# Two-stage gated network behind linear attention: another order of the first batch's blocks on every engine

**Profile.** How to read it: one execution, slowest core, us unless ns; L and a number is a source line. 1 busy time by engine, 2 the same in 40 slices (tenths; PEclk the granted TensorE clock), 3 DMA queues, 4 the chain that set the end, 5 groups by cost and what they waited for, 6 DMA issues and landing times.

```text
span 950.6 us, 14717 instructions
## 1 busy us (share of the span) xinstructions
PE 924.3 (97%) x5972; PEld 862.2 (91%) x5972; DVE 605.2 (64%) x953; ACT 379.9 (40%) x579; POOL 364.0 (38%) x237
## 2 busy tenths in 40 slices
PE   5989899999999999999999998999999999999998
PEld 4789799899999998999999997999999989999987
DVE  6577665657747656576356697866667676666660
ACT  5652432434524434344124244533434343434331
POOL 5785644445436344464304232322132222232220
PEclk9999999999999999999999999999999999999999
DMA  8624515125052151340412302020202020200001
GB/s 285 202 75 147 165 37 192 39 72 196 12 160 96 34 186 48 80 138 12 134 51 94 110 13 73 12 73 24 82 24 72 23 72 23 79 28 16 30 23 55
DMA packets 51203, 78.10 MB, mean 82 GB/s; under 512 B 4417, under 2 KB 23105, under 8 KB 50241
## 3 DMA queue, kind: packets, MB, share of 16 engines
q1 hardware_dynamic: 46528, 67.74, 22.2%
q10 hardware_dynamic: 4608, 9.44, 2.7%
HBM read 57.23 MB, written 18.89 MB: 80 GB/s over the span
## 4 chain that ended last, share of the span: by engine, by line
PE 82%; DVE 9%; DMA 3%; POOL 2%; issue 2%; ACT 1%; SPq 0%; ACTq 0%; DVEq 0%; POOLq 0%
PE psum L450 47%; PE psum L442 28%; PE psum L527 3%; PE psum L612 2%; DMA plain_arena<-in_kT 1%; PE psum L511 1%; PE psum L562 1%; DVE plain_arena L1352 1%; DMA x_dram<-plain_arena 1%; DVE plain_arena L1321 1%; DVE plain_arena L1428 1%; DVE split_arena L1410 1%; POOL split_arena L1667 0%; DVE split_arena L1581 0%; DVE plain_arena L1426 0%
## 5 line engine op out<-in xcount | busy, mean ns | idle before, releaser
L450 PE MATMUL psum<-split_arena 128*128 128x288 f32 x4032 | 561.7, 297 | 9.9 <-ACT plain_arena L896 4.1
L450 PEld LDWEIGHTS psum<-split_arena 128*128 128x128 f32 x4032 | 546.9, 189 | 18.1 <-ACT plain_arena L896 4.8
L442 PE MATMUL psum<-split_arena 128*128 128x512 f32 x1248 | 298.2, 393 | 2.8 <-DVE split_arena L1581 2.6
L442 PEld LDWEIGHTS psum<-split_arena 128*128 128x128 f32 x1248 | 231.9, 189 | 49.7 <-DVE split_arena L1581 3.5
L1756 POOL TENSOR_TENSOR plain_arena<-plain_arena 128x576 f32<-128x576 f32 x64 | 107.7, 1683 | 281.3 <-ACT plain_arena L972 281.3
L1431 DVE SCALAR_TENSOR_TENSOR plain_arena<-plain_arena 128x576 f32<-128x576 f32 x64 | 96.2, 1503 | 2.3
L1426 DVE TENSOR_SCALAR plain_arena<-plain_arena 128x576 f32<-128x576 f32 x64 | 36.0, 563 | 90.5 <-ACT plain_arena L966 90.5
L1689 POOL TENSOR_TENSOR plain_arena<-plain_arena 128x576 f32<-128x576 f32 x32 | 46.5, 1453 | 111.1 <-DVE plain_arena L1365 111.1
L966 ACT ACTIVATE plain_arena<-psum 128x576 f32<-128x576 f32 x64 | 41.6, 650 | 105.6 <-PE psum L450 74.6
L972 ACT ACTIVATE plain_arena<-plain_arena 128x576 f32<-128x576 f32 x64 | 43.7, 683 | 42.9 <-DVE split_arena L1581 39.8
L1581 DVE TENSOR_TENSOR split_arena<-plain_arena,split_arena 128x576 fp32r<-128x576 f32 x64 | 53.2, 832 | 10.7 <-ACT split_arena L978 9.7
(11 more groups left out here) (94 smaller groups left out, 820.4 us busy)
## 6 DMA issues: line engine op xcount, KB each, us to landing
x_dram<-plain_arena ACTq DMA_DIRECT2D x32, 288.0 KB, 2.1
plain_arena<-x_dram SPq DMA_DIRECT2D x8, 1152.0 KB, 5.8
out_rows<-plain_arena SPq DMA_DIRECT2D x36, 256.0 KB, 2.0
plain_arena<-in_kT SPq DMA_DIRECT2D x7, 1152.0 KB, 9.1
plain_arena<-in_q SPq DMA_DIRECT2D x7, 1024.0 KB, 5.7
plain_arena<-in_k SPq DMA_DIRECT2D x7, 1024.0 KB, 5.8
plain_arena<-in_v SPq DMA_DIRECT2D x28, 256.0 KB, 3.1
plain_arena<-in_w_out SPq DMA_DIRECT2D x6, 512.0 KB, 4.1
```

What stands on the lines that cost most here:

```text
L442: mm = e.matmul(out, stat[s], mov[m], start=first and n == 0, stop=last and n == 2, skip_group_check=True)
L450: mm = e.matmul(out[:, h, 0:NH], stat[s], mov[m][:, h * NH:(h + 1) * NH], start=first and n == 0, stop=last and n == 2, skip_group_check=True)
```

**Starting point.**

| | before |
|---|---|
| median of three runs (range) | 953.12 us (949.26 to 953.64) |
| the profiled execution, time | 952.57 us |
| its span | 950.6 us |
| TensorE matmul busy | 924.3 us, 97% |
| VectorE, ScalarE, GpSimd busy | 64%, 40%, 38% |

**Reference program.**

```python
q_s = softmax(q, axis=head_dim); k_s = softmax(k, axis=seq)      # 8 batches, 8 heads, 576 tokens, 64 wide
kv = einsum('bhsd,bhse->bhde', k_s, v)
x = einsum('bhsd,bhde->bhse', q_s, kv)                           # then token-major, 8 x 576 x 512
h = gelu_tanh(x @ w_in); u, v = split(h)                         # w_in 512 x 1024
v_n = (v - mean(v)) / sqrt(var(v) + 1e-6) * g_ln
gated = u * (einsum('ts,bsd->btd', w_sg, v_n) + b_sg)
x = x + gated @ w_out                                            # end of the first network
h = relu(x @ w_in2)
h = h * sigmoid(depthwise_conv3(h, conv_w))
out = h @ w_out2
```

**Modification.** The sync engine loads batch 0's k ahead of v, asks for k of batch 1 (turned) before q, and stores and spreads batch 1's k maxima before the v loads. The other engines take the same instructions in another order; no instruction is added or taken away. The load of batch 1's turned k waits for the last turning of the blocks' tails (`k0_tail_turned`) where it waited for that of the main parts. On GpSimd, k's first subtraction of batch 1 moves behind the second inverse deviation.

```diff
@@ -302,7 +302,7 @@
             def load_kT(b):
 
                 if b == 1:
-                    e.wait_ge(k0_turned, DT)
+                    e.wait_ge(k0_tail_turned, DT)
                 else:
                     e.wait_ge(k_neg, negs(b - 1))
                 if isinstance(b, int) and b == 2:
@@ -330,28 +330,48 @@
                 e.dma_start(place, src).then_inc(arrived, 16)
 
 
-            for d in range(DT):
+            def load_first_k(d):
                 e.dma_start(k_view[:, d, :], kT[0, d * P:(d + 1) * P, :]).then_inc(kT_first_in[d], 16)
+
+            def load_first_q(d):
                 e.dma_start(qs_first[:, d, :, :], q_first[d].rearrange("p (j c) -> p j c", j=NJ)).then_inc(q_first_in[d], 16)
+
+            def load_first_v(d):
                 e.dma_start(vs_first[:, :, d, 0:P], v_first[d].rearrange("p (j c) -> p j c", j=NJ)).then_inc(v_first_in[d], 16)
-                load_w(W_IN[0][d], w_in_raw[0][d])
-            for d in range(DT):
-                load_w(W_IN[1][d], w_in_raw[1][d])
+
+            load_first_k(0)
+            load_first_q(0)
+            load_first_k(1)
+            load_first_v(0)
+            load_first_q(1)
+            load_w(W_IN[0][0], w_in_raw[0][0])
+            load_first_k(2)
+            load_first_v(1)
+            load_first_q(2)
+            load_first_k(3)
+            load_first_v(2)
+            load_first_q(3)
+            load_w(W_IN[1][0], w_in_raw[1][0])
+            load_w(W_IN[0][1], w_in_raw[0][1])
+            load_first_v(3)
+            load_w(W_IN[1][1], w_in_raw[1][1])
+            for half, d in ((0, 2), (1, 2), (1, 3), (0, 3)):
+                load_w(W_IN[half][d], w_in_raw[half][d])
             load_w(W_SG[2], w_sg_raw[2])
             load_w(W_SG[0], w_sg_raw[0])
+            load_kT(1)
             load_q(1)
             e.wait_ge(w_lo, 2)
             load_w(W_SG[1], w_sg_raw[1])
-            load_kT(1)
             load_k(1)
             e.dma_start(gcol, g_ln).then_inc(consts_in, 16)
             e.dma_start(conv, conv_w).then_inc(consts_in, 16)
             e.wait_ge(w_sg_lo[2], 1)
             e.dma_start(bsg, b_sg.partition_broadcast(P)).then_inc(consts_in, 16)
+            spread_kmax(1)
             load_v(1, 0)
             load_v(1, 1)
             load_v(1, NJ - 1)
-            spread_kmax(1)
             for n in range(len(W_OUT)):
                 load_w(W_OUT[n], w_out_raw[n])
 
@@ -663,20 +683,20 @@
                 turn_first_k(1)
                 turn_first_q(0)
                 turn_first_k_tail(1)
+                turn_first_k(2)
                 kv_first_block(1)
-                turn_first_k(2)
                 x_first(0)
+                turn_first_q(1)
                 turn_first_k_tail(2)
-                turn_first_q(1)
                 turn_first_k(3)
                 kv_first_block(2)
                 turn_first_q(2)
                 x_first(1)
                 v_part(0, 0, [0])
                 turn_first_k_tail(3)
+                turn_first_q(3)
                 kv_first_block(3)
                 x_first(2)
-                turn_first_q(3)
                 v_part(0, 0, [1])
                 x_first(3)
                 v_part(0, 0, [2])
@@ -992,34 +1012,34 @@
                 copy_first_k(0)
                 exp_first_q(0)
                 exp_first_k(1)
+                hi_w(0, 0)
+                exp_first_q(1)
+                copy_first_k(1)
                 hi_first_kv(0)
-                hi_w(0, 0)
-                copy_first_k(1)
-                exp_first_q(1)
+                exp_first_k(2)
                 hi_first_q(0)
-                exp_first_k(2)
-                hi_w(0, 1)
+                copy_first_k(2)
                 exp_first_q(2)
                 hi_first_kv(1)
-                copy_first_k(2)
                 exp_first_k(3)
                 hi_x(0, 0)
                 hi_first_q(1)
-                hi_w(0, 2)
+                hi_w(1, 0)
                 exp_first_q(3)
+                hi_w(0, 1)
+                hi_w(1, 1)
                 hi_first_kv(2)
                 hi_first_q(2)
                 copy_first_k(3)
                 hi_x(0, 1)
-                hi_w(0, 3)
+                hi_w(0, 2)
+                hi_w(1, 2)
+                hi_first_q(3)
+                hi_w(1, 3)
                 hi_first_kv(3)
                 hi_x(0, 2)
-                hi_first_q(3)
-                hi_w(1, 0)
-                hi_w(1, 1)
+                hi_w(0, 3)
                 hi_x(0, 3)
-                hi_w(1, 2)
-                hi_w(1, 3)
                 hi_late(W_SG, w_sg_raw, w_sg_hi[2], 2)
                 hi_late(W_SG, w_sg_raw, w_sg_hi[0], 0)
 
@@ -1437,39 +1457,39 @@
                 max_first_q(0)
                 copy_first_k_tail(0)
                 max_first_k(1)
+                max_first_q(1)
                 sum_first_q(0)
                 inverse_first_kv(0)
-                max_first_q(1)
+                max_first_k(2)
+                sum_first_q(1)
                 lo_first_kv(0)
+                max_first_q(2)
                 copy_first_k_tail(1)
-                max_first_k(2)
-                max_first_q(2)
-                sum_first_q(1)
+                max_first_k(3)
                 lo_first_q(0)
                 inverse_first_kv(1)
-                max_first_k(3)
+                max_first_q(3)
                 lo_first_kv(1)
-                max_first_q(3)
+                sum_first_q(2)
                 copy_first_k_tail(2)
-                sum_first_q(2)
                 lo_first_q(1)
+                lo_x(0, 0)
                 inverse_first_kv(2)
-                lo_x(0, 0)
+                sum_first_q(3)
                 lo_first_kv(2)
-                sum_first_q(3)
+                lo_first_q(2)
                 copy_first_k_tail(3)
-                lo_first_q(2)
                 lo_x(0, 1)
                 inverse_first_kv(3)
+                lo_first_q(3)
                 lo_first_kv(3)
                 lo_x(0, 2)
-                lo_first_q(3)
                 lo_x(0, 3)
+                max_k(1, 0)
+                max_k(1, 1)
                 max_q(1, 0)
                 max_q(1, 1)
                 max_q(1, 2)
-                max_k(1, 0)
-                max_k(1, 1)
 
             def body(m, a, n):
 
@@ -1691,23 +1711,25 @@
             def first_attention():
 
                 sub_first_q(0)
+                sub_first_q(1)
                 scale_first_q(0)
-                sub_first_q(1)
+                scale_first_q(1)
+                sub_first_q(2)
                 lo_w(0, 0)
-                sub_first_q(2)
-                scale_first_q(1)
                 sub_first_q(3)
+                scale_first_q(2)
+                lo_w(1, 0)
+                lo_w(1, 1)
+                scale_first_q(3)
                 lo_w(0, 1)
-                scale_first_q(2)
                 lo_w(0, 2)
-                scale_first_q(3)
+                lo_w(1, 2)
+                lo_w(1, 3)
                 lo_w(0, 3)
-                for d in range(DT):
-                    lo_w(1, d)
                 lo_w_sg(2)
                 lo_w_sg(0)
+                lo_w_sg(1)
                 sub_q(1, 0)
-                lo_w_sg(1)
                 sub_q(1, 1)
                 sub_q(1, 2)
 
@@ -1718,11 +1740,14 @@
                     for u in range(NU):
                         scale_q(a, u)
                 inverse_deviation(m, 0)
+                inverse_deviation(m, 1)
                 if start:
                     sub_k(a, 0)
-                inverse_deviation(m, 1)
-                lo_vn(m, 0)
-                inverse_deviation(m, 2)
+                    inverse_deviation(m, 2)
+                    lo_vn(m, 0)
+                else:
+                    lo_vn(m, 0)
+                    inverse_deviation(m, 2)
                 lo_vn(m, 1)
                 lo_vn(m, 2)
                 if start:
```

**Estimate beforehand.** The prediction took TensorE, busy for 97% of the span, to bound the kernel. Its terms, 4 + 3 + 1.6 + 0.5 - 2, made about 7 us off 953.1 us: forecast 946.0 us, range 941.0 to 950.5 us.

**Outcome.** Run time stayed within half a per cent, down by 0.34%.

| | before | changed |
|---|---|---|
| median of 20 runs (range) | 953.71 us (947.97 to 955.96) | 950.41 us (945.45 to 951.88) |
| ratio, 95% interval | | 0.9966 (0.9952 to 0.998) |
| the profiled execution, time | 952.57 us | 950.96 us |
| its span | 950.6 us | 949.0 us |

A forecast was written before the change was run, and what follows sets the result against it.

The forecast's parts named there:

- First stage: Up to the value projection's second part: earlier reduction of k's second block and reordered VectorE start it about 4 us earlier.
- Second stage: From k's first subtraction on GpSimd to TensorE's 24 matmuls: 3 us of wait and 1.6 us of clock gained.
- The earlier maxima: Before k's first subtraction on GpSimd: asking for maxima before v loads cuts its 2.50 us wait, counted within the 3 us.
- Third stage: Around TensorE's 2.13 us store-related wait before 103.41 us: not shortened, and about 2 us of the gain given back.
- way to the other side: Batch 1's earlier loads and ScalarE's new order delay last blocks 3 us; store waits lowering the clock cost 4 more: 955 us.

**Why the prediction was right in one stage and wrong in the next.**

**The outcome and its main cause.** The change made the kernel faster by 0.34% (950.41 against 953.71 us), about half of what was forecast (7 us, to 946.0 us, range 941.0 to 950.5 us). The cause of the gain is the earlier first stage: in the traces the u half of the projection starts 2.94 us earlier. The cause of the missing half is one of the change's own parts, the new order on GpSimd: k's first subtraction of batch 1 behind the second inverse deviation, and the third inverse deviation ahead of the first low part of the normalised v. With these two taken back and all else of the change kept the kernel took 946.1 us, ratio 0.9935 (0.9919 to 0.9951) against the 0.9966 (0.9952 to 0.998) of the whole change. This part costs about 0.3%, some 3 us (4.3 us by the two medians, which were taken beside different runs of the kernel before). That 946.1 us is the forecast figure is chance: that kernel lacks the part from which the forecast drew its largest gain.

**First stage, said to gain about 4 us through an earlier second block of k and a fuller VectorE: right in direction, its size partly luck.** The second part of the value projection starts at 32.29 us, before at 36.07 us, 3.78 us earlier. With the changed loads alone it was 3.15 us, with the changed orders alone 2.7 us. Of the 3.78 us, 1.2 us is a group of six matmuls that no longer falls into a stretch at half clock (1.53 instead of 2.76 us). The prediction counted this as won by the change; but in an execution of the kernel before with nothing changed up to this point (only the order on GpSimd after 50 us was new) the group took 1.54 us and the second part started at 34.58 us. Against that trace the change gains 2.3 us. What was left out of the sum is that 0.84 us is gone again at once: ScalarE waits 4.01 us for the last chunk of the spatial weights where it waited 2.12 us, and TensorE starts the u half only 2.94 us early. The chunk now stands behind two large loads of batch 1; that this place is the cause is not shown, since the wait was 2.93 us in the execution just named, with the loads of before, and 2.16 us with the changed loads alone.

**Second stage, said to gain 3 us of wait and 1.6 us of clock because the second inverse deviation would no longer stand behind the subtraction: wrong, and this is the step that failed.** TensorE's wait there went from 3.08 to 3.44 us, and the 24 matmuls after it from 4.96 to 6.13 us. The prediction took the second inverse deviation, which waited behind the subtraction, for the only thing that held the chain. VectorE was held by the subtraction itself at the same time: its step on 64x1 elements took 1.65 us before, and 1.85 us after, against 0.15 us in the kernels where the subtraction ran elsewhere, and wherever it was held it ended within 0.02 us of the subtraction's end. With the new order on GpSimd alone in the kernel before, where the maxima come late, the time did not change measurably (953.4 us, ratio 1.0012, 0.9997 to 1.0028) although the inverse deviation went ahead: the same step took 2.13 us, and from the second moments group to the split there were 7.91 us instead of 6.97 us. With the changed loads, which bring the maxima early, the old place lets the subtraction run beside the second moments group (where a step of 0.16 us takes 1.34 to 1.37 us), and it is over before the third; the new place puts it beside the third, from which split, GELU and TensorE hang. With the subtraction put behind all low parts of v the kernel took 947.1 us, ratio 0.9946 (0.993 to 0.9962). In the kernels where the subtraction missed the third group the chain from the second group to the split is 5.25 us long, in the changed one 7.62 us. Of the 2.37 us, 1.70 us are the held step. The rest is one instruction of the normalisation (3.11 against 2.43 us, 0.54 us when nothing holds it), which in every kernel ends 0.3 us after the first low part of v on GpSimd; the low part came later against VectorE because the third inverse deviation had been put ahead of it. No run takes that exchange back by itself, so its share of the 3 us is read from the traces only.

The Trainium skill, page "SBUF — State Buffer", section "SBUF: two separate sides", says that VectorE and GpSimd share one pair of ports under an exclusive lock, and that a VectorE operation with two inputs in SBUF is held until the end of a GpSimd instruction that reads SBUF and started first. The trace agrees: the held step adds two columns in SBUF, and 50.40 + 1.85 us is 52.25 us where the subtraction ends at 49.84 + 2.39, 52.23 us. The statistics just ahead of it, with one input, took 0.68 us beside the same subtraction, as long as in the kernels where the subtraction ran elsewhere.

**The earlier maxima: right in what they free, wrong in where.** That the maxima be asked for before the v loads was counted in the same 3 us, as a shorter wait in front of the subtraction. What it does is to bring the subtraction beside the second moments group. With the changed loads alone the subtraction starts at 47.96 instead of 53.66 us, TensorE waits 1.34 us at the place of the 3.08 us, the clock stays up (24 matmuls in 3.45 us), and the kernel took 949.0 us, ratio 0.9967 (0.9952 to 0.9982), as much as the whole change.

**Third stage, said to give back 2 us by the stores and the busy GpSimd: oversized.** The lead over the kernel before went from 2.60 us at 65 us over 2.90 us at 95 us to 2.01 us after the wait for the store, so about 0.6 us in all. In the kernel with the old order on GpSimd it went from 5.4 to 5.2 us. The store wait was 2.13 us before, 3.03 us in the changed kernel and 2.36 us in that one.

**The sum.** In the two traces: 3.78 us, less 0.84 us for the weights' chunk, plus 0.62 us inside the u half (0.98 us less of matmul time and small waits, 0.36 us more of wait before the spatial unit; a lead of 3.56 us there), less 0.96 us at half clock, less 0.59 us up to the end of the store wait: 2.0 us, of which 1.6 us are left at the end of the span. The medians of 20 runs say 3.3 us. Runs of one kernel differ by some us, and the shorter ones had the higher mean clock (0.996 in the run of 945.5 us, 0.991 in that of 951.9 us); which stretches fell to half clock in a run without a trace is not known. The prediction's way to the other side does not add up: 3 us and 4 us on top of 946 us are 953 us, not 955 us, and neither cost appeared in that size.

**What to carry to other kernels.**

Where a small VectorE step takes some ten times its usual duration, look at what GpSimd runs at that moment and whether both end together; then ask of a moved GpSimd instruction not only what it waits for and what stands behind it, but beside which VectorE steps it will run. Removing the wait in front of an instruction, when the instruction also blocks its neighbour, can make the reorder worthless; undoing each part of a bundle of edits by itself finds the part that eats the others' gain. Two edits that shorten the same stretch are not simply added up: up to the u half loads alone and orders alone each brought 2 to 3 us, both together 2.3 to 4.2 us. And before a gain at one place is read from two traces, ask how much that place moves between executions of one kernel, here by up to 1.5 us.

**What the runs showed of the hardware.**

- A VectorE step that adds two columns in SBUF took 0.15 us alone and 1.34, 1.37, 1.65, 1.85, 1.86 and 2.13 us beside a subtraction of 2.4 to 2.6 us on GpSimd, each time ending within 0.02 us of it. An instruction of the normalisation (128x512, one tensor and two columns of scalars as inputs) took 0.54 us alone and 2.42 to 3.11 us beside the low part of 2.4 us on GpSimd, ending 0.3 us after it.
- TensorE's clock fell to its half level (0.50 of 2.4 GHz, so 1.2 GHz) behind waits of 3.08, 3.44, 3.74, 3.75 and 4.02 us before the first spatial unit, and stayed up behind waits of 1.07, 1.34 and 1.35 us at the same place. Behind the long ones the same 24 matmuls took 4.93 to 6.13 us, behind the short ones 3.45 us. How long it stays low was not set by the length of the wait: 6.12 us behind 3.74 us, 4.93 us behind 3.75 us. The Trainium skill, page "TensorE: Matmul & The Clock Gate", section "What's actually happening", gives these two levels, for an idle and for a busy TensorE. The trace agrees, since slices of 1 us inside such a stretch show 0.50, and only the slices at its ends something between.
- At the start of the kernel the profile shows a granted clock of 1.00 from the first slice, but the four transposes of one block of k took 1.06 us at 16.34 us and 0.66 us at 20.10 us in the kernel before, with the same shapes; in the changed kernel the same drop lies between 13.22 us and 18.65 us. In the changed kernel with the old order on GpSimd the column does show 0.50 from 14 to 17 us, and there the same ten matmuls (128x130) take 2.51 us that took 2.50 us in the kernel before under a column of 1.00. What TensorE did at the very start is thus read from durations of equal groups, not from the clock column.
